# Eight instead of six of a pair's twelve value chunks computed from rounded parts

### What does this kernel compute?

```python
mask = q_assign[:, :, :, None] == k_assign[:, :, None, :]
scores = scale * np.matmul(q, k.transpose(0, 1, 3, 2))
scores = np.where(mask, scores, -1000000000.0)
scores = scores - np.max(scores, axis=-1, keepdims=True)
attn = np.exp(scores)
attn = attn / (np.sum(attn, axis=-1, keepdims=True) + 1e-09)
return np.matmul(attn, v)        # 2 batches, 8 heads, 768 tokens, 64 columns, float32
```

### Which lines change?

Chunks with n % 3 of 0 or 1 are cut, eight in a pair, where it was those with an even n, six in a pair. The value parts `vhi` and `vlo` hold four blocks of a head for three, `whole` lies in other memory, and GpSimd's eight subtractions stand in a pair's order as the diff shows.

```diff
+CUTS = 8
...
+    whole = [sb(parts, f"whole{i}", [P, S]) for i in range(2)]
     parts.close()
...
-    vhi = [[sb(split, f"vhi{i}{h}", [P, KC // 2, P], F32R) for h in range(2)] for i in range(2)]
-    vlo = [[sb(split, f"vlo{i}{h}", [P, KC // 2, P], F32R) for h in range(2)] for i in range(2)]
-    whole = [sb(split, f"whole{i}", [P, S]) for i in range(2)]
+    vhi = [[sb(split, f"vhi{i}{h}", [P, CUTS // 2, P], F32R) for h in range(2)] for i in range(2)]
+    vlo = [[sb(split, f"vlo{i}{h}", [P, CUTS // 2, P], F32R) for h in range(2)] for i in range(2)]
...
         if cut:
-            return probs[n // 2 % 2]
+            return probs[n // 3 % 2]
...
+    def is_cut(n):
+        return n % 3 < 2
+
+    def cut_number(n):
+        return 2 * (n // 3) + n % 3
...
             def at(tile, h):
-                return tile[i][h][:, :, h * D:(h + 1) * D]
+                return tile[i][h][:, :, h * D:(h + 1) * D].rearrange("p (a e) d -> p a e d", e=2)
 
             def even(h):
-                return vones[i][h][:, :, h * D:(h + 1) * D].rearrange("p (a e) d -> p a e d", e=2)[:, :, 0, :]
+                return vones[i][h][:, :, h * D:(h + 1) * D].rearrange("p (a e) d -> p a e d", e=3)[:, :, 0:2, :]
...
         def prob_low(p, k):
 
-            pool.wait_ge(probs_ready, 2 * SLOTS * p + 4 * k + 2)
+            pool.wait_ge(probs_ready, 2 * SLOTS * p + 2 * (3 * (k // 2) + k % 2) + 2)
...
             prob_low(p, 3)
+            prob_low(p, 4)
             if more:
                 value_parts(q, i, place)
-            prob_low(p, 4)
+            prob_low(p, 5)
             if first:
                 key_low(q + 1, 1 - i)
             if more:
                 query_high(q + 1, 1 - i)
-            prob_low(p, 5)
+            prob_low(p, 6)
+            prob_low(p, 7)
             if more:
                 query_low(q + 1, 1 - i)
...
-                if cut and n % 2 == 0:
-                    act.activation(whole[n // 2 % 2][:, cols], score, ACT.Exp, scale=SCALE)
-                    op = act.activation(phi[n // 2 % 2][:, cols], score, ACT.Exp, scale=SCALE)
+                if cut and is_cut(n):
+                    act.activation(whole[cut_number(n) % 2][:, cols], score, ACT.Exp, scale=SCALE)
+                    op = act.activation(phi[cut_number(n) % 2][:, cols], score, ACT.Exp, scale=SCALE)
...
-            if cut and n % 2 == 0:
-                k = n // 2
+            if cut and is_cut(n):
+                k = cut_number(n)
                 if n == 0 and half == 0:
                     pe.wait_ge(vparts_done, 2 * p + 2)
                 if half == 0:
-                    pe.wait_ge(plo_done, KC * p + k + 1)
-                hi, lo = vhi[i][h][:, c // 2, :], vlo[i][h][:, c // 2, :]
+                    pe.wait_ge(plo_done, CUTS * p + k + 1)
+                hi, lo = vhi[i][h][:, cut_number(c), :], vlo[i][h][:, cut_number(c), :]
...
-                if n < 2 and half == 0:
+                if n < 3 and half == 0:
                     pe.wait_ge(v_in[i], 32 * (place + 1))
```

### Where does the old version spend its time?

How to read it: one execution, slowest core, us unless ns; L and a number is a source line. 1 busy time by engine, 2 the same in 40 slices (tenths; PEclk the granted TensorE clock), 3 DMA queues, 4 the chain that set the end, 5 groups by cost and what they waited for, 6 DMA issues and landing times.

```text
span 681.9 us, 10280 instructions
## 1 busy us (share of the span) xinstructions
PE 654.1 (96%) x3591; PEld 592.5 (87%) x3591; DVE 406.8 (60%) x738; ACT 331.1 (49%) x666; POOL 277.5 (41%) x201
## 2 busy tenths in 40 slices
PE   6789999999999999999999999999899999999998
PEld 2467787778777877889999999998799999999998
DVE  4855878788888788964853534415357378244040
ACT  4557777778686878772452614424121333033030
POOL 7767665666666567000000000599343594000000
PEclk9899999999999999999999999999899999999999
DMA  8352634527160604040000000440000020000000
GB/s 235 89 144 60 149 100 110 139 71 184 25 162 14 149 17 137 6 151 1 0 0 0 0 0 1 139 138 1 1 0 1 1 93 0 24 36 25 35 36 36
DMA packets 30475, 42.84 MB, mean 63 GB/s; under 512 B 15328, under 2 KB 18144, under 8 KB 30432
## 3 DMA queue, kind: packets, MB, share of 16 engines
q1 hardware_dynamic: 30432, 42.28, 22.1%
HBM read 22.61 MB, written 3.15 MB: 38 GB/s over the span
## 4 chain that ended last, share of the span: by engine, by line
PE 79%; DVE 7%; issue 4%; POOL 3%; POOLq 3%; ACT 2%; DMA 1%; DVEq 0%; SPq 0%; ACTq 0%
PE ps_v L1138 8%; PE ps_x L1247 7%; PE ps_x L1248 7%; PE ps_x L1249 7%; PE ps_s L1247 6%; PE ps_s L1249 6%; PE ps_s L1248 6%; PE ps_v L1249 5%; PE ps_v L1247 5%; PE ps_v L1248 5%; PE ps_s L1114 4%; PE ps_x L1090 4%; PE ps_s L1115 4%; DVE halfmax L1476 2%; PE ps_v L1131 2%
## 5 line engine op out<-in xcount | busy, mean ns | idle before, releaser
L1476 DVE TENSOR_REDUCE halfmax<-ps_x 128x1 f32<-128x384 f32 x186 | 101.2, 553 | 46.3 <-PE ps_x L1090 44.4
L642 POOL TENSOR_TENSOR plo<-whole,phi 128x768 fp32r<-128x768 f32 x42 | 76.6, 1824 | 56.0 <-ACT phi L801 54.5
L1090 PE MATMUL ps_x<-k,q 128*128 128x384 f32 (+1 forms) x186 | 89.0, 481 | 6.9 <-DVE halfmax L1476 3.7
L1138 PE MATMUL ps_v<-probs,vones 128*128 128x384 f32 x200 | 79.9, 486 | 0.1
L1114 PE MATMUL ps_s<-q,k 128*128 128x384 f32 x192 | 69.0, 359 | 0.6 <-ACT phi L801 0.6
L514 POOL TENSOR_SCALAR t1h<-stage 128x1536 fp32r<-128x1536 f32 x1 | 1.5, 1473 | 161.0 <-PE ps_x L1249 161.0
L1115 PE MATMUL ps_s<-q,k 97*128 97x384 f32 (+1 forms) x192 | 64.8, 338 | 0.0
L1090 PEld LDWEIGHTS ps_x<-k,q 128*128 128x128 f32 (+1 forms) x186 | 35.5, 191 | 24.9 <-DVE halfmax L1476 8.2
L800 ACT ACTIVATE whole<-ps_s 128x384 f32<-128x384 f32 x84 | 41.7, 496 | 28.3 <-PE ps_s L1115 27.4
L803 ACT ACTIVATE probs<-ps_s 128x384 f32<-128x384 f32 x100 | 43.9, 496 | 19.9 <-PE ps_s L1115 19.4
L1701 DVE TENSOR_TENSOR xt<-xt,ps_x 128x384 f32<-128x384 f32 x16 | 8.9, 554 | 68.4 <-PE ps_x L1249 68.4
(11 more groups left out here) (344 smaller groups left out, 1862.4 us busy)
## 6 DMA issues: line engine op xcount, KB each, us to landing
k<-kh SPq DMA_DIRECT2D x28, 192.0 KB, 3.3
q<-qh SPq DMA_DIRECT2D x28, 192.0 KB, 3.6
qraw<-in_q_t SPq DMA_DIRECT2D x8, 384.0 KB, 4.6
kraw<-in_k_t SPq DMA_DIRECT2D x8, 384.0 KB, 5.2
vones<-in_v SPq DMA_DIRECT2D x16, 192.0 KB, 4.2
stage<-in_w_ch SPq DMA_DIRECT2D x4, 768.0 KB, 5.4
out_t<-xt SPq DMA_DIRECT2D x16, 192.0 KB, 1.9
k<-kl SPq DMA_DIRECT2D x14, 192.0 KB, 3.9
```

The source lines that it names most:

```text
L642: pool.tensor_tensor(plo[k % 2][:, :], whole[k % 2][:, :], f32(phi[k % 2][:, :]), ALU.subtract).then_inc(plo_done, 1)
L1090: pe.matmul(rough_bank(q, n), q1[i][h][r, t * P:(t + 1) * P], k1[i][h][r, half * HALF:(half + 1) * HALF], start=True, stop=True).then_inc( ...
L1138: mm = pe.matmul(dst, vones[i][h][:, c, :], whole_probs(n, cut)[:, cols], start=(c == 0), stop=(c == KC - 1))
L1476: dve.tensor_reduce(halfmax[:, n // 2, n % 2:n % 2 + 1], rough_bank(q, n), AX.X, ALU.max).then_inc(halfmax_ready, 1)
```

### How fast was the old version?

| | before |
|---|---|
| median of 3 runs | 685.53 us |
| profiled execution: its time, its span | 683.75 us, 681.9 us |
| TensorE (PE) busy | 654.1 us, 96% |
| GpSimd (POOL) busy | 277.5 us, 41% |
| ScalarE (ACT) busy | 331.1 us, 49% |
| VectorE (DVE) busy | 406.8 us, 60% |
| one pair, 120.4 to 151.8 us: PE, POOL, ACT busy | 30.61, 20.48, 23.52 us of 31.40 |

### What happened to the run time?

Slower: a run takes 3.0% more time than it did.

The changed kernel took 707.59 us (median of four runs, 706.02 to 708.48) against 686.71 us for the kernel before on the same chip: a ratio of 1.0303, 95% interval 1.0268 to 1.0337, some 21 us slower. The direction was forecast, the size was not: 696 us was predicted, with 704 us as the upper end.

The account below looks back on a forecast made before the run. The prediction took the attention pairs to be bound by TensorE, executing in program order and stopped by late operands. Six pairs losing 1.5 us each (9 us) plus 2 us in pair 0 gave +11 us: 696 us, range 686 to 704.

Parts of the forecast that it names:

- Where the stops come: TensorE stops for late low parts at chunk 1, about 0.8 us, and chunks 4 and 9, about 0.8 to 1 us each.
- the loss of a pair, 1.5 us: Six pairs each lose 1.5 us to TensorE's stops, net of the 0.5 us saved and some absorbed idle: 9 us.
- the saving of 0.5 us: Two more cut chunks in a pair save TensorE 4 x 0.12, about 0.5 us; seven cut pairs about 3.3 us.
- The prediction's strongest case for the other side: GpSimd runs ahead of slightly delayed TensorE, stops under 0.3 us a pair, about 683 us; faster by over 0.5%: 0.12.
- 2 us for pair 0: In pair 0, needing the second low part a chunk earlier adds about a slot, 2 us, to a 2.7 us stop.

### Why the prediction had the direction right and the size wrong

**The main cause.** The two more cut chunks of a pair need two more subtractions on GpSimd, 1.83 us each, and TensorE, which works in a fixed order, stands still until the low parts are there. Its waits for low parts rose from 3.1 us in 2 to 20.6 us in 20. With half of each subtraction left out, and ScalarE's and TensorE's work, the larger value splitting and the new place of `whole` kept, the loss fell from 3.03% to 0.54% (688.64 us); with the order of GpSimd's work in the first pair changed as well, the kernel was 0.5% faster than the old one (680.54 us). What the change costs is therefore GpSimd's time for these subtractions. The additional exponentials of ScalarE take back most of the saving, as told below, but are not the loss. Halving brings all subtractions together to 56.9 us, below the 76.6 of the old kernel (102.7 in the changed one), so it shows that the loss lies in their time, but not whether it comes by late low parts or by holding up VectorE.

**Where the stops come: right.** The prediction named chunk 1 (behind the query masks), chunk 4 (behind the key subtraction) and chunk 9 (behind the query rounding). The trace has the stops there. At these three chunks pair 3 falls back by 1.1, 0.6 and 1.1 us, 2.9 together, against about 0.8 plus twice 0.8 to 1 in the prediction.

**Step that failed: the loss of a pair, 1.5 us.** The prediction took its stops, subtracted the saving of 0.5 us and some idle of TensorE that would be absorbed, and set 1.5 us for each of six pairs, 9 us. Measured were 3.2 us on average in pairs 1 to 5 and 1.5 in pair 6, 17.7 together. The stops themselves were sized about right; what failed is what was taken off them. Three parts of that step were off:

- The 0.5 us saved was mostly used up elsewhere. A head's result is copied out of PSUM by ScalarE behind the exponentials of a chunk that is now cut, and TensorE can't begin the next head before that. In the trace from 60 to 226 us TensorE's weight loads waited 0.4 us in 2 for that copy in the kernel before; in the changed one, and with halved subtractions and the first pair's order:

```profile
PEld ps_v L1140 <- ACT sums L823: 4.2, 13, 0.4
```

```profile
PEld ps_v L1143 <- ACT sums L826: 5.6, 17, 0.4
```

  The second half of a head's first chunk starts 0.95 and 1.02 us behind the first (a pair's two heads, mean of pairs 1 to 5, in both of these kernels) for 0.70 and 0.72 before: some 0.5 us a pair. The pairs of the last kernel, whose low parts are rarely late, gain only about 0.2 us each instead of 0.5.
- Little idle of TensorE was there to be absorbed: 0.8 of 31.4 us in a pair of the old kernel. And the next limit lay close behind the low parts. When moving GpSimd's work in every pair shortened the waits for low parts from 20.6 to 5.4 us (697.66 us, 1.84% slower than the old kernel), TensorE's waits for VectorE's maxima rose from 2.9 to 9.0 us.
- GpSimd's lateness goes round. Query rounding, two low parts, query subtraction, low part, masks and chunk 1's low part follow one another without a pause, about 14.7 us, and then TensorE needs some 20 us until VectorE has zeroed the queries that the next rounding waits for: 34.7 us, the measured period of a pair, for 31.4 before. (In the old kernel TensorE took chunk 1, which needed no low part, 12.4 us after the query rounding, and the way back took 19.0.) A second way round leads over the transfers of the query's low part to the key rounding and chunk 4. It is the one that the chain of work that ended last takes in pairs 2 and 3 of the changed kernel:

```profile
145.20 3.91 DMA q<-ql
...
156.61 0.44 PE ps_v L1140
```

  Cutting that one alone, by moving the key work behind chunk 4, left 706.21 us: the first way, and VectorE's maxima, are almost as long. Which of them a pair would be held by with the others gone was not separated.

The prediction's strongest case for the other side, that the lag settles once GpSimd runs ahead, fails on this: GpSimd does have 3.6 to 3.9 us of idle in a pair, but in front of an instruction that has to wait for VectorE, so it can't use it to get ahead.

**Step that failed: 2 us for pair 0.** The place was right, the size was not: pair 0 cost 5.6 us. Chunk 1 stopped for 5.55 us where chunk 2 had stopped for 2.7 (changed kernel, then the kernel before), and then TensorE ran slower.

```profile
42.75 0.69 PE L1140 MATMUL ps_v<-phi,vhi 128*128 128x384 f32 x1 [5.55 <-POOL plo L649]
```

```profile
42.71 0.44 PE L1131 MATMUL ps_v<-phi,vhi 128*128 128x384 f32 x1 [2.75 <-POOL plo L642]
```

The stretches of the changed kernel, with the granted clock behind the busy times, and one of the kernel before:

```profile
40.00:42.00 2.00, 0.00 (x0) 0.00 (x0) 0.00 (x0) 0.00 (x0) 1.74 (x2) 0.58 0.94 238
42.00:44.00 2.00, 1.25 (x4) 1.25 (x5) 0.00 (x0) 0.00 (x0) 1.75 (x2) 0.50 0.96 214
44.00:46.00 2.00, 2.00 (x10) 1.90 (x8) 0.84 (x2) 0.00 (x0) 1.34 (x2) 0.50 0.89 343
```

```profile
42.00:44.00 2.00, 1.29 (x7) 1.17 (x7) 0.29 (x1) 0.00 (x0) 1.74 (x2) 1.00 1.04 220
```

After the 5.55 us without work the granted clock was 0.50, the lower level of 1.2 GHz, from 42 to 46 us; after the old stop of 2.7 us it was 1.00. From the start of chunk 1 to that of chunk 2 TensorE took 4.7 us, and 2.7 to 3.0 us in three kernels with the same products where the clock stayed at 1.00: 1.7 to 2.0 us for the clock, on top of a slot of 3.0 us that the chunk comes earlier. The other 0.8 us of the pair came at chunk 9. With chunk 1's low part put in front of the masks and the query subtraction, in this pair alone, the clock stayed at 1.00 and the lag at the start of pair 1 was 0.7 us, all of it from before the pair's first value product.

**A cost that the prediction did not have.** GpSimd's subtractions also slow VectorE. In the kernel before, thirteen spare ones in GpSimd's gaps, read by nothing, cost 0.7%, though TensorE's waits for low parts hardly grew (3.5 us for 3.1). VectorE's products of two SBUF tiles are longer while GpSimd subtracts (line, count, shortest, median and longest ns from 60 to 226 us; kernel before, then the changed one), and one with an input in PSUM is not (`qraw` below: in the kernel before every second one ran wholly beside a subtraction, in 544 to 545 ns, and the others beside none, in 553 to 555):

```profile
L1494 DVE TENSOR_TENSOR xt<-xt,sums x30: 291/294/1285, 73.4 to 223.8; 128x128 f32 x24, 128x128 f32<-128x128 f32 x6
...
L1471 DVE TENSOR_TENSOR qraw<-qraw,ps_s x10: 544/549/555, 87.6 to 215.9; 128x384 f32<-128x384 f32 x10
```

```profile
L1503 DVE TENSOR_TENSOR xt<-xt,sums x26: 291/1375/1921, 79.1 to 224.9; 128x128 f32 x24, 128x128 f32<-128x128 f32 x2
...
L1480 DVE TENSOR_TENSOR qraw<-qraw,ps_s x10: 536/542/555, 60.5 to 201.1; 128x384 f32<-128x384 f32 x10
```

The Trainium skill says the same in "SBUF — State Buffer", section "SBUF: two separate sides": GpSimd and VectorE share a pair of SBUF ports that one instruction holds to its end, and a VectorE instruction with two SBUF inputs contends for it with a GpSimd instruction that reads SBUF. The trace agrees: 294 ns became 1375 in the median. How much of the 21 us goes this way is not settled: halving the subtractions shortens both the lateness and the blocking. TensorE's waits in the changed kernel put it second: those for low parts grew by 17.5 us, those for VectorE's maxima not at all (2.9 us for 3.7). But the two hide each other: where GpSimd's order was changed in every pair and low parts were rarely late, pairs 1 to 5 still cost 2.3 us each, and the thirteen spare subtractions cost about 1 us a pair.

### What carries over to other kernels?

Before work is moved to an engine with idle time, write down for each result when its consumer will take it, and what stands ahead of it in that engine's queue: 43% busy over the span (69% in a pair) did not keep low parts from coming late in 20 places. Then follow a late result round to whatever starts the next repetition, since a stop that feeds its own cause is paid in every one of them. And a gain of TensorE counts only if the next engine in line (here ScalarE, freeing PSUM) is as quick.

### What did the runs show of the hardware that was not expected?

- VectorE, with both inputs in SBUF, waits for a subtraction on GpSimd to end: 128x128 elements took 0.29 us alone and 1.55 us beside a spare subtraction that began 0.06 us earlier. A VectorE instruction with one input in PSUM stayed at 544 to 545 ns (128x384 elements) beside a subtraction of 1.83 us, for 553 to 555 without one.
- A stop of TensorE of 5.55 us was followed by a granted clock of 0.50 for about 4 us, and one of 2.7 us at the same place by 1.00; the slower stretch cost 1.7 to 2.0 us besides the stop.
- The spare subtraction (128x768, one tile as both inputs and output, float32) took 1.47 us on GpSimd, the low part of the same shape, from two tiles into a rounded one, 1.83. Which of the differences counts was not tried.
